# The first three triangular inverses of a chunked recurrence, by halves instead of row by row

## The edit

For the first three blocks the row steps on DVE are gone. POOL does row steps 1 to 14 on both 16 x 16 diagonal halves of a matrix in one instruction (28 instructions of up to 112 elements a partition). DVE then turns the block twice, once within each matrix (into the other half of `xt`) and once as before. PE multiplies the coupling matrix with one half's inverse (64 products into PSUM bank 6), DVE masks the result, PE multiplies by the other half's inverse (64 products into bank 7), and DVE adds the corner into `xt`. In slot -1 (first block) the turning stands ahead of `lkt`'s masking; in slots 1 and 3 it stands ahead of `turn_w`, and both groups of products, the masking and the addition stand around `svu`. POOL's scaling of `a` moves ahead of its steps. The products that spread the inverse decays use banks 4 and 5 alone instead of 4 to 7 by turns, and wait for one scaling more. `both` and the corner's operand lie in a buffer that is free until slot 5. Blocks from the fourth on are inverted as before.

```diff
-    SHARED, SPLIT = 18, 3
+    HALVES, HC = 3, C // 2
...
+    ws_all = sb("ws", [T, 2 * C * C + C])
+    ws = ws_all[:, 0:2 * C * C].rearrange("p (n t s) -> p n t s", n=2, s=C)
+    corner = moe["pair"][:, 1, 0:G * H * HC].rearrange("p (q s) -> p q s", s=HC)
+    later = sb("later", [T, 1])
...
+    HALF1, HALF2 = 6, 7
...
-        return EXPAND + n % 2 * BP
+        return EXPAND
...
+    def substitute_halves(engine, n, tmp, own, step):
+
+        at0 = n % 2 * C * C
+        d = ws_all[:, at0:at0 + 2 * (HC * C + HC)].rearrange("p (x y) -> p x y", x=2)[:, :, 0:HC * C].rearrange("p x (t s) -> p x t s", s=C)
+        for j in range(1, HC - 1):
+            below = HC - 1 - j
+            size = [T, 2, below, j]
+            part = tmp[:, 0:HC].rearrange("p (x t) s -> p x t s", x=2)[:, :, 0:below // 2 + 1].rearrange("p x t s -> p x (t s)")
+            part = part[:, :, 0:below * j].rearrange("p x (t s) -> p x t s", s=j)
+            own(2 * j - 1)
+            engine.tensor_tensor(part, d[:, :, j + 1:HC, j:j + 1].to_broadcast(size), d[:, :, j:j + 1, 0:j].to_broadcast(size), ALU.mult).then_inc(step, 1)
+            own(2 * j)
+            engine.tensor_tensor(d[:, :, j + 1:HC, 0:j], d[:, :, j + 1:HC, 0:j], part, ALU.add).then_inc(step, 1)
+
+    def halved(c):
+
+        m = c // G + 1
+        return m if c % G == G - 1 and 0 <= m < HALVES else None
...
+            first_ones = inverts and n < HALVES
+            if first_ones:
+                scale_a(c + LEAD + 1)
             if inverts:
                 def own(m):
                     pool.wait_ge(steps, n * STEPS + MADE + m)
 
                 if part == 0:
                     pool.wait_ge(turned, n + 1)
+                    if first_ones:
+                        g.memset(ws[:, n % 2, HC:, 0:HC], 0.0)
                     g.memset(flat(ws[:, n % 2])[:, 0:C * C:C + 1], 1.0).then_inc(steps, 1)
-                js = list(range(1, SHARED if n < SPLIT else C - 1))[part * PER:(part + 1) * PER]
-                early = n < SPLIT and part == G - 1
+                js = list(range(1, C - 1))[part * PER:(part + 1) * PER]
 
             def solve(js):
                 substitute(g, ws[:, n % 2], tmp, own, steps, js)
 
             def done():
-                if n < SPLIT:
-                    own(2 * SHARED - 1)
-                    pool.sem_inc(steps, 2 * (C - 1 - SHARED))
                 own(STEPS)
                 pool.sem_inc(solved, 1)
 
-            if inverts and early:
-                solve(js)
-                done()
-            if real(c + LEAD + 1):
-                scale_a(c + LEAD + 1)
-            if inverts and not early:
+            if inverts and not first_ones:
                 solve(js[0:PER // 2])
             if real(c + LEAD + 1):
+                if not first_ones:
+                    scale_a(c + LEAD + 1)
                 scale_kb(c + LEAD + 1)
-            if inverts and not early:
+            if inverts and not first_ones:
                 solve(js[PER // 2:])
                 if part == G - 1:
                     done()
+            if first_ones and part == 0:
+                substitute_halves(g, n, tmp, own, steps)
+                own(2 * (HC - 1) - 1)
+                pool.sem_inc(steps, 2 * (C - HC))
+                done()
...
+        def half1(m):
+
+            if m is None:
+                return
+            pe.wait_ge(half_turned, m + 1)
+            for q in range(G * H):
+                n, h = m * G + q // H, q % H
+                for i in range(B):
+                    ins = mm(ps[b_rows(i), HALF1, q * HC:(q + 1) * HC], lkt[b_rows(i), n % LEAD, h % Z, i // 2 * J + h // Z],
+                             xt[b_rows(i), (m + 1) % 2, 0:HC, q], start=True, stop=True)
+            ins.then_inc(pe_half1, 1)
+
+        def half2(m):
+
+            if m is None:
+                return
+            pe.wait_ge(corner_out, m + 1)
+            for q in range(G * H):
+                for i in range(B):
+                    upper = slice(b_rows(i).start, b_rows(i).start + HC)
+                    ins = mm(ps[upper, HALF2, q * HC:(q + 1) * HC], corner[b_rows(i), q], xt[b_rows(i), m % 2, HC:, q], start=True, stop=True)
+            ins.then_inc(pe_half2, 1)
...
+            if c < 0:
+                half1(halved(c))
...
+            if c >= 0:
+                half1(halved(c))
+            else:
+                half2(halved(c))
...
+            if c >= 0:
+                half2(halved(c))
...
+        def turn_halves(m):
+
+            if m is not None:
+                dve.wait_ge(solved, m + 1)
+                upto(dve, pe_u, m * G)
+                vec.transpose(flat(xt[:, m % 2]), flat(ws[:, m % 2]))
+                vec.transpose(xt[:, (m + 1) % 2], ws[:, m % 2].rearrange("p t s -> p s t")).then_inc(half_turned, 1)
+
+        def corners(m):
+
+            if m is not None:
+                if m == 0:
+                    dve.wait_ge(later_made, 2)
+                dve.wait_ge(pe_half1, m + 1)
+                vec.tensor_tensor(corner, ps[:, HALF1, 0:G * H * HC].rearrange("p (q s) -> p q s", s=HC),
+                                  later[:].unsqueeze(2).to_broadcast([T, G * H, HC]), ALU.mult).then_inc(corner_out, 1)
+
+        def join(m):
+
+            if m is not None:
+                dve.wait_ge(pe_half2, m + 1)
+                x = xt[:, m % 2, HC:, 0:G * H].rearrange("p t q -> p q t")
+                vec.tensor_tensor(x, x, ps[:, HALF2, 0:G * H * HC].rearrange("p (q t) -> p q t", t=HC), ALU.add).then_inc(xt_out, 1)
...
+            if c < 0:
+                turn_halves(halved(c))
...
             if c >= 0:
+                turn_halves(halved(c))
                 turn_w(ca + 2)
+            else:
+                corners(halved(c))
+                join(halved(c))
...
+            if c >= 0:
+                corners(halved(c))
...
+            if c >= 0:
+                join(halved(c))
...
-            if c % G == G - 1 and 0 <= c // G + 1 < NB:
+            if c % G == G - 1 and HALVES <= c // G + 1 < NB:
                 m = c // G + 1
                 dve.wait_ge(solved, m + 1)
-                if m < SPLIT:
-                    def own(n):
-                        if n > 2 * SHARED - 1:
-                            dve.wait_ge(late_steps, m * 2 * (C - 1 - SHARED) + n - (2 * SHARED - 1))
-                    upto(dve, pe_u, m * G)
-                    substitute(vec, ws[:, m % 2], xt[:, (m + 1) % 2], own, late_steps, range(SHARED, C - 1))
-                    own(2 * (C - 1) - 1)
```

More of the change, by code:

```diff
@@ L76, in whole @@
     lc = sb("lc", [T, C, C])
-    ws = sb("ws", [T, 2, C, C])
+    ws_all = sb("ws", [T, 2 * C * C + C])
+    ws = ws_all[:, 0:2 * C * C].rearrange("p (n t s) -> p n t s", n=2, s=C)
+    corner = moe["pair"][:, 1, 0:G * H * HC].rearrange("p (q s) -> p q s", s=HC)
+    later = sb("later", [T, 1])
     tmp = sb("tmp", [T, C, C])
@@ L80, in whole @@
     ident = sb("ident", [T, T])
-    both = sb("both", [T, 2, 2, C])
+    both = moe["pair"][:, 1, G * H * HC:G * H * HC + T].rearrange("p (a b c) -> p a b c", a=2, b=2)
     pick = sb("pick", [T, 2, BP])
@@ L95, in whole @@
     spread = [sem(f"spread{i}") for i in range(2)]
-    consts, cleared, steps, late_steps = sem("consts"), sem("cleared"), sem("steps"), sem("late_steps")
+    consts, cleared, steps, later_made = sem("consts"), sem("cleared"), sem("steps"), sem("later_made")
     w_turned, scanned, wex_out, winc_out, winv_out = (sem(n) for n in ("w_turned", "scanned", "wex_out", "winc_out", "winv_out"))
@@ L105, in whole @@
     s_added, s_done = sem("s_added"), sem("s_done")
+    half_turned, pe_half1, corner_out, pe_half2 = (sem(n) for n in ("half_turned", "pe_half1", "corner_out", "pe_half2"))
     lc_out, turned, solved, xt_out = sem("lc_out"), sem("turned"), sem("solved"), sem("xt_out")
@@ L491, in spread_winv @@
                 pe.wait_ge(winv_out, n + 1)
-                upto(pe, kb_scaled, n - 1)
+                upto(pe, kb_scaled, n)
                 for i in range(BP):
@@ L897, in _ @@
         vec.memset(first[:, :, 0:1], 1.0)
-        for i in range(4):
+        vec.memset(later[:], 1.0).then_inc(later_made, 1)
+        for i in (0, 1, 2, 3, HALF2):
             ins = vec.memset(ps[:, i], 0.0)
@@ L904, in _ @@
                                for i in range(2))
-        vec.tensor_tensor(both[:], low_rows, high_rows, ALU.add).then_inc(both_made, 1)
+        vec.tensor_tensor(both, low_rows, high_rows, ALU.add).then_inc(both_made, 1)
+        dve.wait_ge(later_made, 1)
+        vec.tensor_tensor(later[:], mask[:, HC:HC + 1], later[:], ALU.subtract).then_inc(later_made, 1)
         for c in SLOTS:
```

## The computation

```python
for t in range(S):
    y[:, :, t] = einsum('bhd,bhde->bhe', rt, state)
    Sa = einsum('bhde,bhe->bhd', state, at)
    state = state * wt[:, :, None, :] - einsum('bhd,bhe->bhde', Sa, bt) \
            + einsum('bhd,bhe->bhde', vt, kt)
...
x = (1 / (1 + exp(-(x @ w_gate)))) * (x @ w_val) @ w_out
h = x @ w_in
x = (h * (1 / (1 + exp(-1.702 * h)))) @ w_out2
```

## The kernel as it stood

| | |
|---|---|
| median of 3 runs | 1223.01 us |
| profiled execution, its time / its span | 1225.4 us / 1223.3 us |
| busy over the span: PE, DVE, ACT, POOL | 89%, 49%, 36%, 39% |
| chain that ended last, by engine | PE 77%, DVE 8%, issue 4%, ACT 4%, POOL 3% |
| 61 to 76 us: PE, DVE, POOL busy | 0.00, 14.14, 13.12 of 15 us |
| 110 to 126 us: PE, DVE, POOL busy | 2.77, 15.11, 13.69 of 16 us |
| 164 to 177 us: PE, DVE, POOL busy | 2.96, 12.07, 6.99 of 13 us |
| 285 to 600 us: PE, DVE, POOL busy | 306.35, 179.09, 204.03 of 315 us |
| granted clock (share of full): 61 to 76, 110 to 126, 164 to 177, 285 to 600 us | 0.57, 0.53, 0.50, 0.98 |

### Its profile

How to read it: one execution, slowest core, us unless ns; L and a number is a source line. 1 busy time by engine, 2 the same in 40 slices (tenths; PEclk the granted TensorE clock), 3 DMA queues, 4 the chain that set the end, 5 groups by cost and what they waited for, 6 DMA issues and landing times.

```text
span 1223.3 us, 39704 instructions
## 1 busy us (share of the span) xinstructions
PE 1092.2 (89%) x17196; PEld 906.1 (74%) x17196; DVE 602.3 (49%) x896; ACT 437.6 (36%) x738; POOL 479.7 (39%) x746
## 2 busy tenths in 40 slices
PE   4535667788998999999999999998999999999998
PEld 2434556566777777777777777777899999999997
DVE  7586577446754555555543333234344343434343
ACT  3422324334543344333433222234333333333332
POOL 2763327573565767666775800045201010100000
PEclk8676668888999999999999999999999999999999
DMA  6434213764476666666654454489201010100000
GB/s 99 61 62 96 33 23 85 205 194 142 138 191 176 158 159 172 171 182 161 166 174 133 130 148 143 147 279 321 72 26 48 1 47 0 47 0 21 0 21 21
DMA packets 207006, 136.15 MB, mean 111 GB/s; under 512 B 166017, under 2 KB 184193, under 8 KB 206849
## 3 DMA queue, kind: packets, MB, share of 16 engines
q1 hardware_dynamic: 194592, 126.33, 38.8%
q10 hardware_dynamic: 12256, 7.51, 2.3%
HBM read 107.61 MB, written 21.23 MB: 105 GB/s over the span
## 4 chain that ended last, share of the span: by engine, by line
PE 77%; DVE 8%; issue 4%; ACT 4%; POOL 3%; DMA 2%; ACTq 2%; SPq 1%; DVEq 0%; POOLq 0%
PE ps L430 6%; PE ps L419 6%; PE ps L1195 5%; PE ps L1194 5%; PE ps L1193 5%; PE ps L432 5%; PE ps L431 4%; PE ps L1213 4%; PE ps L1212 4%; PE ps L1214 4%; PE ps L476 2%; PE ps L433 2%; PE ps L434 2%; PE ps L478 2%; PE ps L477 2%
## 5 line engine op out<-in xcount | busy, mean ns | idle before, releaser
L182 POOL TENSOR_TENSOR ws<-ws,tmp 128x84 f32<-128x84 f32 (+10 forms) x321 | 188.0, 586 | 25.1
L179 POOL TENSOR_TENSOR tmp<-ws 128x84 f32<-128x84 f32 (+10 forms) x321 | 179.1, 558 | 22.6
L430 PE MATMUL ps<-x_a,gv 128*128 128x512 f32 x288 | 128.4, 446 | 28.4 <-ACT pair L672 17.0
L1030 POOL CAST x_a<-x_in 128x1536 f32 (+1 forms) x6 | 8.8, 1470 | 321.6 <-PE ps L1216 190.6
L1275 DVE TENSOR_TENSOR g<-pair,ps 128x512 f32<-128x512 f32 x96 | 66.0, 688 | 134.7 <-ACT pair L1254 134.7
L1195 PE MATMUL ps<-wo_hi,gv 128*128 128x320 f32 x384 | 118.7, 309 | 0.0
L1194 PE MATMUL ps<-wo_lo,gv 128*128 128x320 f32 x384 | 118.5, 309 | 0.0
L1193 PE MATMUL ps<-wo_hi,gv 128*128 128x320 f32 x384 | 118.2, 308 | 0.0
L432 PE MATMUL ps<-x_a,gv 128*128 128x512 f32 x288 | 116.2, 404 | 0.0
L431 PE MATMUL ps<-x_l,gv 128*128 128x512 f32 x288 | 115.8, 402 | 0.0
L1254 ACT ACTIVATE pair<-ps 128x512 f32<-128x512 f32 x96 | 57.5, 599 | 147.5 <-PE ps L1216 147.5
(11 more groups left out here) (133 smaller groups left out, 2330.9 us busy)
## 6 DMA issues: line engine op xcount, KB each, us to landing
gv<-gv_t SPq DMA_DIRECT2D x60, 768.0 KB, 6.0
wo<-wo_t SPq DMA_DIRECT2D x60, 320.0 KB, 3.5
gv_t<-gv SPq DMA_DIRECT2D x12, 768.0 KB, 4.2
winv_kb<-winv SPq DMA_DIRECT2D x120, 40.0 KB
nat_w<-w_dram SPq DMA_DIRECT2D x96, 40.0 KB, 2.4
nat_v<-v_dram SPq DMA_DIRECT2D x192, 20.0 KB, 2.0
nat_r<-r_dram SPq DMA_DIRECT2D x192, 20.0 KB, 3.4
wo_t<-wo SPq DMA_DIRECT2D x12, 320.0 KB, 4.6
```

Of the source, the lines that this page charges most:

```text
L179: engine.tensor_tensor(tmp[:, 0:below, 0:j], ws[:, j + 1:C, j:j + 1].to_broadcast([T, below, j]), ws[:, j:j + 1, 0:j].to_broadcast([T, bel ...
L182: engine.tensor_tensor(ws[:, j + 1:C, 0:j], ws[:, j + 1:C, 0:j], tmp[:, 0:below, 0:j], ALU.add).then_inc(step, 1)
L430: mm(out, hi[:, cols], x_a[:, at0, m], start=m == 0, stop=False)
```

## Expected

The recurrence was taken to bound the kernel up to about 180 us, with PE 97% busy from 285 us. 25.6 us saved less 6 given back (4 fourth block, 2 stalls), about 19.5 net, gave 1203.5 us, range 1195 to 1212.

## Measured

The edit saved 1.0% of the run time.

With the change the kernel took 1208.18 us (median of 8 runs, 1205.35 to 1215.99) against 1221.05 us for the kernel before on the same occasions; the ratio is 0.990, 95% interval 0.9873 to 0.9928, so about 9 to 15.5 us were saved. Ten later runs of the same kernel gave a median of 1212.59 us against 1222.8 us: 0.993, 0.9903 to 0.9956. The profiled execution took 1208.58 us, its span is 1206.9 us.

A forecast was written before the change was run, and what follows sets the result against it.

The forecast's parts named there:

- The recurrence: Up to about 180 us it, not PE's work, bounds the kernel; early savings should reach the end unless another engine falls behind.
- the half steps of the first block: First block on POOL: 28 steps from 36.2 us, 0.42 us each plus issue, some 12.6 us, done near 50 us.
- 14.3 + 6.7 + 4.6 = 25.6 us saved in three blocks: PE's waits of 16.3, 10.8 and 8.7 us go, less 2 us in block one, 4.1 us each in two and three.
- 2 us for further gaps on PE that nothing releases: 384 new products lengthen PE's program, which already shows 3.0 us stalls released by nothing; 2 us charged for more.
- 4 us given back: Fourth block: POOL gets it only about 17 us earlier, DVE waits some 6 us more, about 4 reach the chunk's end.

## Looking back

### Why the prediction was right in its direction and too hopeful by 5 to 9 us

The main cause of the measured outcome: the thirteen row steps on DVE, behind which PE stood idle for 16.3, 10.8 and 8.7 us, are gone, but 768 additional matmul records entered PE's program at a point where PE waits for its program, and took back about 17 of the 26 us that this frees (20 in a second trace of the same kernel). Each of the first three blocks has two groups of such products. Chunk 4 is called finished when DVE starts its last copy into `y_nat`. When PE was kept about as long by 8 wide records a group instead of 128 small ones (which leaves out the right corners), chunk 4 was finished 25.8 us earlier than before the change; with 128 it was finished 9.1 us earlier. With 64 it was 18.0 us earlier, and with 256 it was 12.2 us later and the kernel took 1232.87 us.

- *The recurrence (chunk after chunk waiting for the last one's state), not PE's work, bounds the kernel up to about 180 us, and a saving there reaches the end.* Right in kind. The changed kernel's lead was 9.1 us at chunk 4 and 12.9 us at the end by medians. What reaches the end varies by several us, since the stretch of chunks 5 to 12 took 257.7 us in this kernel and 265.3 us before, with the same records.
- *POOL does the half steps of the first block in about 12.6 us and is done near 50 us.* Measured 12.6 us, done at 50.75 us.
- *14.3 + 6.7 + 4.6 = 25.6 us saved in three blocks after the new work in the path is paid, 4.1 us for each of the blocks two and three.* As long as the records are few, this is about what was measured. With the wide products (8 records a group) the first product that uses each of the three inverses started 13.0, 20.6 and 26.9 us earlier than before the change, where the terms add up to 14.3, 21.0 and 25.6. In the changed kernel it was 8.5, 7.6 and 8.6 us: only the first block gained, and what blocks two and three freed was used up. In slot 1 (which finishes chunk 1), from the scaling of the state to the end of the products behind `svu`, the kernel before took 6.8 us (104.05 to 110.84), 1.1 us of it a gap of the kind below, and the wide one 10.7 us (92.43 to 103.11): 3.9 us more for the new work's place. The changed kernel took 17.3 us there (97.86 to 115.11), 6.6 us more for the records alone.
- *2 us for further gaps on PE that nothing releases.* This is the step that failed, by size: the term was about 17 us, not 2. Such gaps were seen before the change (1.1 to 3.0 us), but three of the six, 5.6 us (they end at 110.28, 115.32 and 167.86 us), lay in time in which PE would have waited for DVE anyway. With the wait gone such gaps are exposed, and they come by the count of instructions: 127 or 128 matmul records with as many weight loads. Each ends 1.2 to 1.6 us after a packet of the instruction queue has landed. The Trainium skill's page "Runtime: NRT & Kernel Launch", section "Instruction fetch mechanics", says that an engine's instruction memory is refilled in blocks of 16 KiB, 256 instructions, while the current one is executed, and that crossing a boundary is mostly hidden. The block agrees with the trace: 256 instructions from gap to gap, and the instruction queue's packets of about 16 KB, 126 before, 129 with 64 records a group, 132 with 128 and 138 with 256, one for every 128 matmul records added. That it is hidden does not hold in these slots, where a boundary cost up to 2.6 us in the changed kernel; the measurement decides.
- *4 us given back because DVE would wait for POOL at the fourth block, as POOL gets it only 17 us earlier and the slots that need it move up by 25.* This step failed too. POOL was done 4.9 us ahead of DVE's turn (212.84 and 217.75 us), and not only because the slots had moved up by no more than 9 us: with the wide products DVE's turn moved up by 24.6 us, POOL began the block 17.2 us earlier, and yet it was done 7.1 us ahead. The prediction left out POOL's wait in the middle of the block for the transfer of the inverse decays, which DVE's row steps had held back. It was 14.5 us before the change, 5.9 us in the changed kernel and 3.7 us with the wide products.

By the prediction's terms the lead would have been 23.6 us at chunk 4 and 19.5 us at the end; it was 9.1 us at chunk 4 (6.0 us in a second trace of the same kernel) and 12.9 us at the end by medians (10.2 us in ten later runs). The failed term for the gaps is partly made up by the 4 us that were not given back and by the shorter stretch of chunks 5 to 12, which was not foreseen and whose cause was not found. That the final time came as near as it did, when chunk 4 was 14.5 us off, is partly luck.

### What to carry to other kernels

Where an engine runs short instructions and idles for others, its unexplained gaps are part of the budget: count the records between them before adding small instructions, and charge those at the spacing of the gaps (here 3.0 to 4.0 us for 128 small matmuls that compute for 1.3 us). A wait that a change removes may hide such gaps, so the saving is the wait less the gaps hidden under it. Fewer and wider products are worth more there than less arithmetic. And when a change takes work off one engine, follow what that engine starts next: here an earlier reciprocal on DVE shortened a wait on POOL that the forecast had left standing.

### What the runs showed of the hardware that was not expected

- When PE runs small fp32 products without other waits, the starts behind two neighbouring gaps are 3.5 to 4.3 us apart for 128 matmul records and 128 weight loads. In the changed kernel it was 4.2 to 4.3 us in slot 1 and 3.6 to 3.9 us in slot 3. The windows of these stretches (us, length, busy time and records of PE, PEld, DVE, ACT and POOL, then granted clock, DMA share, GB/s) show the DMA engines 40% busy in the first and 2% in the second:

```profile
105.72:118.55 12.83, 6.95 (x383) 6.11 (x383) 5.20 (x6) 0.00 (x0) 5.07 (x16) 0.50 0.40 76
```

```profile
156.85:168.01 11.16, 6.71 (x382) 5.87 (x383) 5.15 (x6) 0.00 (x0) 4.22 (x12) 0.50 0.02 4
```

So the gaps stand even where hardly anything else is transferred. The three instruction packets behind these stretches took 1.0 to 1.4 us in slot 1 and 0.9 us in slot 3; whether the other transfers slow them was not tried apart.

- A small fp32 product is two matmul records: 64 products are 128 records.
- DVE's turn within each matrix, which reads with a stride of 32 elements, took 1.90 us where the straight one of the same size took 1.25 us.
